# Last layer of an attention + experts kernel: products lag three groups over four banks, w_out split partly in the last expert tile, pauses filled with matmuls

**Trace summary.** The page is one execution under the profiler, slowest core; times in us unless marked ns, Lnnn a source line. Parts: engine busy times, 40 slices in busy tenths (PEclk is TensorE's granted clock), DMA queues, the critical chain, the costliest instruction groups (busy, mean ns, idle before and its releaser), DMA issues.

```text
span 896.0 us, 15085 instructions
## 1 busy us (share of the span) xinstructions
PE 831.0 (93%) x4728; PEld 737.3 (82%) x4729; DVE 482.6 (54%) x938; ACT 411.4 (46%) x748; POOL 486.0 (54%) x251
## 2 busy tenths in 40 slices
PE   7999999999999729999998999999937999999997
PEld 6899999999999727888886888888726888998896
DVE  6788788877887662322322322322225675575564
ACT  3777777777777511211111111211124565565544
POOL 8654466445656918889999998989141020000000
PEclk9999999999999958999999999999978999999999
DMA  4212111211150438685554554444233020000000
GB/s 129 61 41 80 40 40 40 66 52 40 40 161 10 157 102 279 236 301 180 184 176 137 179 176 154 160 143 170 89 104 143 1 71 16 21 1 0 36 1 36
DMA packets 51360, 90.74 MB, mean 101 GB/s; under 512 B 9280, under 2 KB 18496, under 8 KB 50816
## 3 DMA queue, kind: packets, MB, share of 16 engines
q1 hardware_dynamic: 39984, 65.29, 22.5%
q10 hardware_dynamic: 7904, 13.77, 4.5%
q0 software_dynamic: 3440, 11.27, 4.1%
HBM read 73.26 MB, written 17.06 MB: 101 GB/s over the span
## 4 chain that ended last, share of the span: by engine, by line
PE 85%; DVE 6%; ACT 3%; POOL 2%; issue 2%; DMA 1%; DVEq 0%; POOLq 0%; ACTq 0%
PE ps L1348 10%; PE ps L1350 10%; PE ps L1349 10%; PE ps L1210 5%; PE ps L1240 4%; PE ps L1256 4%; PE ps L1258 4%; PE ps L1257 4%; PE ps L1241 4%; PE ps L1450 3%; PE ps L1435 3%; PE ps L1437 3%; PE ps L1451 3%; PE ps L1436 3%; PE ps L1452 3%; PE ps L1201 3%
## 5 line engine op out<-in xcount | busy, mean ns | idle before, releaser
L561 POOL TENSOR_TENSOR W<-stage,W 128x2048 fp32r<-128x2048 f32 x36 | 165.4, 4596 | 2.7
L902 DVE TENSOR_REDUCE mx<-ps 128x1 f32<-128x384 f32 x225 | 119.4, 550 | 19.4 <-PE ps L1210 19.4
L558 POOL TENSOR_TENSOR W<-stage,zcol 128x2048 fp32r<-128x2048 f32 x34 | 122.4, 3600 | 9.5 <-PE ps L1350 9.1
L914 DVE TENSOR_TENSOR pl__76<-ps,ph 128x576 fp32r<-128x576 f32 x144 | 107.9, 749 | 35.4 <-ACT ps L700 35.4
L695 ACT ACTIVATE ph<-ps 128x576 fp32r<-128x576 f32 x144 | 93.9, 652 | 50.9 <-PE ps L1241 49.8
L700 ACT ACTIVATE ps<-ps 128x576 f32<-128x576 f32 x144 | 93.5, 649 | 0.0
L1348 PE MATMUL ps<-W,xh 128*128 x200 | 81.9, 409 | 5.6 <-POOL W L561 3.8
L760 ACT CAST hh<-ps 128x512 fp32r<-128x512 f32 x50 | 26.9, 590 | 131.1 <-PE ps L1387 131.1
L1256 PE MATMUL ps<-ph,vs 128*65 128x288 f32 x288 | 86.1, 299 | 0.4 <-ACT ot L667 0.4
L1258 PE MATMUL ps<-ph,vs 128*65 128x288 f32 x288 | 84.9, 295 | 0.0
L1257 PE MATMUL ps<-pl__76,vs 128*65 128x288 f32 x288 | 84.7, 294 | 0.0
(11 more groups left out here) (182 smaller groups left out, 1967.5 us busy)
## 6 DMA issues: line engine op xcount, KB each, us to landing
stage<-in_moe_w_dram SPq DMA_DIRECT2D x32, 1024.0 KB, 5.1
y_slots<-ys ACTq DMA_DIRECT2D x25, 256.0 KB, 2.0
x_slots<-ring SPq DMA_DIRECT2D x22, 256.0 KB, 3.4
xs<-x_slots ACTq DMA_DIRECT2D x22, 256.0 KB, 2.7
kn<-in_k_dram SPq DMA_DIRECT2D x16, 288.0 KB, 3.2
vn<-in_v_dram SPq DMA_DIRECT2D x16, 288.0 KB, 2.8
stage<-in_moe_w_in_dram SPq DMA_DIRECT2D x4, 1024.0 KB, 4.8
stage<-in_moe_w_out_dram SPq DMA_DIRECT2D x4, 1024.0 KB, 5.4
```

The lines of the kernel that those rows point to most:

```text
L558: pl.tensor_tensor(W[:, slot, 0, part], stage[:, j % 2, :], zcol[:, :].to_broadcast([P, WPIECE]), ALU.add).then_inc(wh_done, 1)
L561: pl.tensor_tensor(W[:, slot, 1, part], stage[:, j % 2, :], W[:, slot, 0, part].bitcast(F32), ALU.subtract).then_inc(w_ready, 1)
L902: ve.tensor_reduce(mx3[:, i:i + 1], ps[:, bank_of(hh, ("m", i)), 0:PIECE], AX_X, ALU.max).then_inc(m_ev, 1)
```

**Old kernel.**

| | us |
|---|---|
| time, median of 3 runs | 897.87 (896.73 to 898.87) |
| the profiled execution, its own time | 897.78 |
| its span in the profile | 896.0 |
| TensorE matmuls busy | 831.0 (93%) |
| VectorE busy | 482.6 (54%) |
| ScalarE busy | 411.4 (46%) |
| GpSimd busy | 486.0 (54%) |
| share of TensorE in the chain that ended last | 85% |
| mean granted clock of TensorE | 0.967 |

**Computes.**

```python
def _attn_ref(q, k, v):                      # q, k, v: 2 x 8 x 1152 x 64
    q_pool = q.reshape(B, H, S // 2, 2, D).mean(axis=3)
    scores = scale * np.matmul(q_pool, k.transpose(0, 1, 3, 2))
    scores = scores - np.max(scores, axis=-1, keepdims=True)
    attn = np.exp(scores)
    attn = attn / (np.sum(attn, axis=-1, keepdims=True) + 1e-09)
    return np.matmul(attn, v).astype(np.float32)

def _moe_ref(x, w_gate, w_noise, noise, w1, w2):     # x: 1152 x 512, 8 experts of 512 x 1024 x 512
    logits = x @ w_gate
    noise_scale = np.log1p(np.exp(x @ w_noise))
    noisy_logits = logits + noise_scale * noise
    top2 = np.argpartition(-noisy_logits, 2, axis=1)[:, :2]
    ...
            h = np.maximum(x[mask] @ w1[e], 0.0)
            out[mask] += top2_w[mask, k, None] * (h @ w2[e])

def _moe2_ref(x, w_in, w_out):               # w_in: 512 x 2048, w_out: 2048 x 512
    h = x @ w_in
    g = h * np.cos(h)
    return (g @ w_out).astype(np.float32)
```

**Change tried.** It does six things: (1) in the last layer the output's products come three groups after the hidden ones, and the hidden values rotate over four banks (3 to 6), so that the turned tokens have bank 7 alone; (2) pieces 0 and 1 of w_out are split while the last expert tile's second product runs, in the half of the slot that held w1, and pieces 2 and 3 in four halves at groups 2 to 5 of block 0; (3) each gather of a token's second row signals a semaphore of its own, so that scaling the first row waits for the first row alone; (4) output is stored and its banks are released one by one, by 128 tokens; (5) TensorE runs matmuls on old data, whose results nobody reads, after the last expert tile (38), after each of the first three turned token tiles (8) and in the first head's maxima (4 each); (6) in the first two heads the first scores come ahead of the group that stood before them.

```diff
...
 RING = 10
+HALF = 1024
+WARM_Y = 38
+WARM_F = 8
+LAG = 3
+HBANKS = 4
 NDIRECT = 3
...
 FIRST_BANK = {("n", 0): 6, ("n", 1): 7, TAIL: 1, ("k", 3): 0}
-WARM = 8
+WARM = 7
+WARM_M = 4
...
                 else:
-                    sp.wait_ge(gather_in2, 32)
+                    sp.wait_ge(second_in2, 16)
                     sp.wait_ge(ol_done, j - 1)
...
             for blk in range(NBLK):
-                sp.wait_ge(out_ev, BLK_T * (blk + 1))
-                sp.dma_start(out[blk * BLK:(blk + 1) * BLK, :].rearrange("(m p) n -> p m n", p=P), osb[:, :, :]
-                             ).then_inc(out_stored, 16)
-            sp.wait_ge(out_stored, 16 * NBLK)
+                for m in range(BLK_T):
+                    i = BLK_T * blk + m
+                    sp.wait_ge(out_ev, i + 1)
+                    sp.dma_start(out[i * P:(i + 1) * P, :], osb[:, m, :]).then_inc(out_stored, 16)
+            sp.wait_ge(out_stored, 16 * BLK_T * NBLK)
...
                         in_offset=bass.IndirectOffsetOnAxis(ap=pos2_u[:, i, n:n + 1], axis=0)
-                    ).then_inc(gather_in[i % BLK_T], 16)
+                    ).then_inc((gather_in, second_in)[n][i % BLK_T], 16)
...
-            def cycle(p, hh, main, prep, before, ahead=True):
+            def cycle(p, hh, main, prep, before, ahead=True, early=False):
...
                         o_move(p, hh - 2)
+                    first, second = (PLACES[j][0:0], PLACES[j][0:2]) if early and j == 0 else (PLACES[j][0:1], PLACES[j][1:2])
                     def moves(places):
...
-                    moves(PLACES[j][0:1])
+                    moves(first)
                     if main:
...
                                       scale=QK_SCALE).then_inc(ph_done, 1)
-                    moves(PLACES[j][1:2])
+                    moves(second)
                     if main:
...
             act.wait_ge(zeroed, FILLS)
-            cycle(0, 1, True, True, False)
-            cycle(0, 2, True, True, True)
+            cycle(0, 1, True, True, False, early=True)
+            cycle(0, 2, True, True, True, early=True)
             with act.Fori(1, NHEAD // 2 - 1) as p:
...
+            def high_out(j):
+
+                act.wait_ge(stage_in[j % 2], 16 * (2 * (E + 1) + j // 2 + 1))
+                sc.copy(W[:, 1, 0, j * WPIECE:(j + 1) * WPIECE], stage[:, j % 2, :]).then_inc(oh_done, 1)
+
+            def high_half(k):
+
+                j, part = divmod(k, 2)
+                act.wait_ge(stage_in[j], 16 * (2 * (E + 1) + 2))
+                at = 2 * WPIECE + k * HALF
+                sc.copy(W[:, 1, 0, at:at + HALF], stage[:, j, part * HALF:(part + 1) * HALF]).then_inc(oh_done, 1)
+
             def tile_steps(t, first=False, left=3, more=None, stored=0):
...
                     store_y(t - 1)
+                if left == 0:
+                    for j in range(2):
+                        high_out(j)
+                    sc.activation(sine[:, :], halfpi[:, :], ACT.Sin)
                 if left >= 1:
...
-                act.wait_ge(gather_in[i % BLK_T], 32 * (i // BLK_T + 1))
+                act.wait_ge(gather_in[i % BLK_T], 16 * (i // BLK_T + 1))
                 first = yg[:, i % BLK_T, 0, :]
...
                 sc.copy(fh[blk % 2][:, :, m * P:(m + 1) * P],
-                        ps[:, 6 + i % 2, :].rearrange("p (c n) -> p c n", c=DC)).then_inc(fh_ev, 1)
+                        ps[:, 7, :].rearrange("p (c n) -> p c n", c=DC)).then_inc(fh_ev, 1)
...
                 at_least(act, n_done, g)
-                sc.activation(ra[:, :], ps[:, 3 + g % 3, 0:BLK], ACT.Identity, scale=1.0 / (2 * pi),
+                sc.activation(ra[:, :], ps[:, 3 + g % HBANKS, 0:BLK], ACT.Identity, scale=1.0 / (2 * pi),
                               bias=roundc[:, 0:1]).then_inc(a_done, 1)
...
                     if m == 0:
-                        at_least(act, out_stored, 16 * blk)
+                        at_least(act, out_stored, 16 * BLK_T * blk)
                     sc.copy(osb[:, m, :], ps[:, m, :]).then_inc(out_ev, 1)
-            def high_out(j):
-
-                act.wait_ge(stage_in[j % 2], 16 * (2 * (E + 1) + j // 2 + 1))
-                sc.copy(W[:, 1, 0, j * WPIECE:(j + 1) * WPIECE], stage[:, j % 2, :]).then_inc(oh_done, 1)
-
-            high_out(0)
-            sc.activation(sine[:, :], halfpi[:, :], ACT.Sin)
             for step in TILE_STEPS:
...
                 blk, f = divmod(g, F2C)
-                if f == 2 and blk > 0:
+                if f == LAG and blk > 0:
                     block_end(blk - 1)
...
                 cos_of(g)
-                if blk == 0 and f in (1, 4, 7):
-                    high_out(1 + f // 3)
+                if blk == 0 and 2 <= f < 6:
+                    high_half(f - 2)
                 if blk + 1 < NBLK and 8 <= f < 8 + len(TILE_STEPS):
...
+            def low_out(j):
+
+                dve.wait_ge(oh_done, j + 1)
+                ve.tensor_tensor(W[:, 1, 1, j * WPIECE:(j + 1) * WPIECE], stage[:, j % 2, :],
+                                 W[:, 1, 0, j * WPIECE:(j + 1) * WPIECE].bitcast(F32), ALU.subtract).then_inc(ol_done, 1)
+
+            def low_half(k):
+
+                j, part = divmod(k, 2)
+                dve.wait_ge(oh_done, 2 + k + 1)
+                at = 2 * WPIECE + k * HALF
+                ve.tensor_tensor(W[:, 1, 1, at:at + HALF], stage[:, j, part * HALF:(part + 1) * HALF],
+                                 W[:, 1, 0, at:at + HALF].bitcast(F32), ALU.subtract).then_inc(ol_done, 1)
+
             def low_x(t):
...
                     low_x(t + 2)
+                if left == 0:
+                    dve.wait_ge(rt_loaded, 16)
+                    ve.tensor_copy(pos2_u[:, :, :], rt2[:, :, 0:2]).then_inc(rt2_done, 1)
+                    low_out(0)
                 move_y(t)
+                if left == 0:
+                    low_out(1)
...
-            dve.wait_ge(rt_loaded, 16)
-            ve.tensor_copy(pos2_u[:, :, :], rt2[:, :, 0:2]).then_inc(rt2_done, 1)
...
                 dve.wait_ge(xa_done, i + 1)
-                dve.wait_ge(gather_in[i % BLK_T], 32 * (i // BLK_T + 1))
+                dve.wait_ge(second_in[i % BLK_T], 16 * (i // BLK_T + 1))
                 first = yg[:, i % BLK_T, 0, :]
...
                 ve.tensor_tensor(fl[blk % 2][:, :, m * P:(m + 1) * P],
-                                 ps[:, 6 + i % 2, :].rearrange("p (c n) -> p c n", c=DC),
+                                 ps[:, 7, :].rearrange("p (c n) -> p c n", c=DC),
                                  fh[blk % 2][:, :, m * P:(m + 1) * P].bitcast(F32), ALU.subtract).then_inc(fl_ev, 1)
...
-            def low_out(j):
-
-                dve.wait_ge(oh_done, j + 1)
-                ve.tensor_tensor(W[:, 1, 1, j * WPIECE:(j + 1) * WPIECE], stage[:, j % 2, :],
-                                 W[:, 1, 0, j * WPIECE:(j + 1) * WPIECE].bitcast(F32), ALU.subtract).then_inc(ol_done, 1)
-
-            low_out(0)
             for step in TILE_STEPS:
...
                 blk, f = divmod(g, F2C)
-                hp = ps[:, 3 + g % 3, 0:BLK]
+                hp = ps[:, 3 + g % HBANKS, 0:BLK]
                 dve.wait_ge(a_done, g + 1)
...
                 ve.tensor_tensor(gg[:, f % 2, :], hp, cs[:, :], ALU.mult).then_inc(g_done, 1)
-                if blk == 0 and f in (1, 4, 7):
-                    low_out(1 + f // 3)
+                if blk == 0 and 2 <= f < 6:
+                    low_half(f - 2)
                 if blk + 1 < NBLK and 8 <= f < 8 + len(TILE_STEPS):
...
-            def cycle(p, hh, main, prep, before, av_before, ahead=True):
+            def cycle(p, hh, main, prep, before, av_before, ahead=True, early=False):
                 for j in range(KC):
+                    if early and j == 0:
+                        scores_t(p, hh, 0)
                     for n, slot in enumerate(PLACES[j]):
...
                                 turn_o(p, hh - 2)
-                        if n == 0 and main:
+                        if n == 0 and main and not (early and j == 0):
                             if j == 3:
...
                 last.then_inc(m0_done, 1)
+                for i in range(WARM_M if c > 0 else 0):
+                    pe.matmul(ps[:, 0, 0:PIECE], qat[:, 0, 0:P], kt[:, 0, 0:PIECE], start=True, stop=True)
             for i in range(2):
...
             pe.wait_ge(gate_in, 64)
-            cycle(0, 1, True, True, False, False)
-            cycle(0, 2, True, True, True, True)
+            cycle(0, 1, True, True, False, False, early=True)
+            cycle(0, 2, True, True, True, True, early=True)
             with pe.Fori(1, NHEAD // 2 - 1) as p:
...
                 pe.wait_ge(x2_done, i + 1)
-                at_least(pe, fl_ev, i - 1)
+                at_least(pe, fl_ev, i)
                 for c in range(DC):
-                    last = pe.transpose(ps[:, 6 + i % 2, c * P:(c + 1) * P], yg[:, i % BLK_T, 0, c * P:(c + 1) * P], ident[:, :])
```

(30 more changed lines are left out.)

**Effect.** The kernel now needs 1.5% less time.

The changed kernel takes 884.78 us (median of 4 runs, 882.67 to 885.45) against 897.69 us before: a ratio of 0.9852, 95% interval 0.9831 to 0.9872, or 11.5 to 15.2 us less. The forecast was 886.3 us. The profiled span went from 896.0 to 883.7 us.

A forecast was written before the change was run, and what follows sets the result against it. TensorE was taken to bound the last layer, losing time to idling and a slow clock. Savings of 1.4 + 1.0 + 5.6 + 1.8 + 1.3 + 0.5 = 11.6 us from 897.87 gave 886.3 us, range 882.0 to 891.5 us.

The forecast's parts named there:

- The waits in the blocks: Last layer: output products waited 7.0 us for low parts of g and 1.6 us for banks; 5.6 us saved, 3.0 us left.
- four halves in a row still run slower than TensorE, so I leave 3.0 us: Block 0 of the last layer: w_out low parts split in halves still delay the elementwise chain; 3.0 us of waits remain.
- the first products: Start of block 0, last layer: some nine hidden products at half clock, every 0.32 us, lose 1.4 us; old-data matmuls prevent it.
- the second fall: Inside the last layer's blocks: TensorE's clock of 0.91 over 680 to 700 us costs 1.8 us, to be regained.
- The pause: In front of block 0 of the last layer: 1.0 us saved by the shorter gather chain and faster turns together.
- the scaling: Before block 0: the last scaling of a gathered first row, 0.73 us, leaves the chain because that row lands earlier.
- the single bank: Before block 0: only one bank for turned tokens, which gives back part of the 0.73 us gained; no separate size.
- The store by banks: End of the kernel: 4.0 us of storing follow the last bank's copy; a third of the bytes should save 1.3 us.
- The first head: First slice, TensorE 7 tenths busy at 9 tenths clock: the changed order and matmuls may give 0.5 us.
- The way to slower: Before block 0: 62 old-data matmuls at fallen clock take 26.7 us in a 19 us pause; ends near 899 or 901 us.

**Why the prediction was right, with two terms mis-sized.**

The forecast was faster, 886.3 us in a range of 882.0 to 891.5; the time is 884.78 us (897.69 before). The main cause is that TensorE no longer stands still or slow inside the last layer's blocks. The stretch from the first hidden product to the last copied bank (the blocks) went from 217.99 to 206.36 us, 11.6 of the 15.1 us that the traces show from the last expert result on; the waits ahead of output products went from 8.7 to 1.0 us. Of the 11.6 us, 8.3 us come back when the lag of three groups with its fourth bank and the new places of the w_out split are undone together, all else kept.

- The waits in the blocks (forecast 5.6 us, 3.0 us of 8.6 left): right in kind, too small. 7.7 us went. The step that was mis-sized is "four halves in a row still run slower than TensorE, so I leave 3.0 us": the halves of the last two w_out pieces, split between the elementwise steps of block 0. The third group of lag carries nearly all of what they cost, and the largest wait of a lag of two isn't the split's at all: with two groups of lag and three banks alone put back it is 1.81 us at the first output product (1.80 us in the kernel before), and only 0.9 us fall among the halves. Lag put back alone costs 3.1 us of blocks, the split in its old places alone 4.2 us, both 8.3 us. So neither part is the cause by itself; lag and fourth bank were not tried apart. The 1.6 us for the output banks went by releasing them one by one; they stayed away with a lag of two.
- The clock (1.4 us for the first products, 1.8 us for the second fall): right. Without the filling matmuls the last layer is 1.9 to 2.3 us longer, 1.6 us of it in the blocks, and the clock is at half for the first products. The second fall has another cause than a lack of filling: it stayed with the filling alone added to the old kernel (granted clock 0.66 over 685 to 690 us), was absent with everything but the filling, and came back with the waits when lag and split were both undone (0.91 and 0.87 in windows of 5 and 10 us, 1.8 us lost), and also behind a wait of 2.37 us with the split alone undone. It is a second price of the waits.
- The pause, from the copy of the last expert result to the first hidden product (1.0 us forecast; it went from 18.61 to 16.64 us): too small, and the missing part is the largest. GpSimd's first gather takes 0.96 us instead of 2.60 us, 1.64 us less, because VectorE's subtractions of the first two w_out pieces now end before it starts instead of the first one running beside it; with the split alone put back in its old places the gather took 2.63 us again and the pause was 2.17 us longer. The prediction looked at what the split does to the elementwise chain and not at what runs beside it. What it said of the scaling (0.73 us off the chain) and the single bank (part of that given back) holds: with one semaphore for both gathers the pause is 0.5 to 0.9 us longer, and with two banks and fewer filling matmuls it is 0.6 to 1.0 us shorter (15.98 and 16.05 us in two kernels, against 16.64 and 17.03 us in two traces of the changed one).
- The store by banks (1.3 us): right. From the last copy to the end it is 2.48 us instead of 3.99 us, and 4.00 us with one store for each block put back.
- The first head (0.5 us): open. The weight split behind the attention starts at 296.94 us on average in eight traces with the new head and at 297.42 us in five with the old one, with a spread of 1.8 and 1.3 us. That agrees with the forecast and doesn't show it.
- The way to slower, filling matmuls at half clock that hold back real work, did not happen, since they start right behind full work at full clock. A small form of it is real: added alone to the old kernel, where the slow gather leaves 2.95 us between the first 38 of them and the first turned tile, the clock fell and the pause grew from 18.61 to 19.34 us. With the split alone in its old places it was 2.43 us, and the clock fell to half there too; so the filling keeps the clock up only together with the early split. The old kernel with the filling alone gained 0.15% (ratio 0.9985, 0.9972 to 0.9999).

The terms don't all close. Of the 11.6 us in the blocks, 7.7 us are waits and about 3.1 us clock (1.4 us in the first products, which ran at half clock from 674.0 to 676.5 us and a little on, and 1.7 us in the second fall, by the granted clock of 0.83 over 690 to 700 us of the kernel before); some 0.8 us stay unassigned. And the last layer's 15.1 us are more than the 12.9 us between the medians, and than the 11.1 us that the forecast had for it (11.6 us without the first head). Ahead of it the changed kernel's first trace was 2.8 us behind; a second trace of the same kernel was not (655.59 us against 655.41 us until the last expert result), so that was no cost of the change. In that second comparison, on another chip, the medians are 897.90 and 883.20 us, 14.7 us apart, as are the last layers of its trace and of the kernel before. So that the forecast lies within 1.5 us of the measured 884.78 us is in part luck: its terms were 3.6 to 4.0 us too small, and some 2 us of that don't show between the medians, which the spread of the part ahead can account for.

**What to carry to other kernels.**

Where an in-order engine feeds an elementwise chain that feeds it back, put the extra work of the chain where the feeding engine has slack, and look for the group by which the chain must have caught up: here moving the four halves moved a wait of 1.0 us into one of 1.6 us, and only moving that deadline by two groups removed it (206.3 to 204.6 us of blocks). Waits of some 2 us can cost twice, once as such and once by the clock that falls behind them (1.7 us here). Filling matmuls repair only the clock, some 2 us here, and they must reach close to the next real work: with 2.95 and 2.43 us between them the clock fell, with 0.76 us (the changed kernel) and 1.41 us (one semaphore for both gathers) it stayed full.

**What the runs showed of the hardware that was not expected.**

A gather issued by GpSimd took 0.94 to 0.98 us on its engine, but longer when it had begun inside a VectorE operation with two inputs in SBUF, 0.09 us or more after its start. In the kernel before, the subtraction of a w_out piece (two tensors of 128x2048) ran from 657.76 to 660.05 us and the first gather from 658.28 to 660.88 us: it ended 0.83 us after the subtraction. Shorter operations do the same, the addition of the two gathered rows (second trace of the changed kernel) and a step of the elementwise chain (first trace):

```profile
663.30 0.75 DVE L1153 SCALAR_TENSOR_TENSOR yg<-yg,rt 128x512 f32<-128x512 f32 x1 [5.52 <-DMA yg<-y_slots,pos_u]
663.47 1.41 POOL L641 DMA_INDIRECT yg<-y_slots,pos_u  x1 [0.30 <-issue]
...
715.27 0.56 DVE L1181 SCALAR_TENSOR_TENSOR rt__139<-rn,rt 128x384 f32<-128x384 f32 x1
715.36 1.29 POOL L641 DMA_INDIRECT yg<-y_slots,pos_u  x1 [39.60 <-PE ps L1459]
```

The gathers end 0.83 and 0.82 us after them. In the thirteen traces 52 of the 234 gathers in the last layer took 1.01 to 2.63 us; every one had begun 0.09 to 0.56 us after the start of such an operation, and ended 0.81 to 0.84 us after its end. The 28 that began inside a VectorE operation with one input in PSUM took 0.94 to 0.95 us. The Trainium skill, page "SBUF — State Buffer", section "SBUF: two separate sides", says that the port pair VectorE and GpSimd share is an exclusive lock, held for the whole instruction, also by a VectorE operation with two SBUF inputs against a GpSimd operation that reads SBUF. By that rule, the trace agrees for a gather that comes second. The other way round it doesn't show a lock for the whole instruction: additions that began inside a gather took 0.75 us as always, and four that began 0.05 to 0.08 us before one took 0.78 to 0.81 us.

This may be part of why the pause varies: in the first trace of the changed kernel none of the first nine gathers was held up and it is 16.64 us, in the second three took 1.41, 1.01 and 1.38 us and it is 17.03 us. But with one store for each block two took 1.44 and 1.05 us, and it is 16.66 us.

TensorE's clock went to half not only in the long pause but behind waits of some 2 us amid work: at 690.6 us of the kernel before, behind 1.80 and 2.34 us with 4.4 us of work between; behind a single one of 2.37 us with the old split alone; behind one of 1.80 us with the filling alone added to the old kernel. With lag 2 alone it stayed full behind one of 1.81 us. The length of the last wait doesn't decide it; what does, these runs don't show.

The same expert stage ended up to 5.2 us apart in thirteen traces (654.35 to 659.54 us). Stretches that begin at an event behind it repeat better: the blocks took 206.3 to 206.4 us in five traces of kernels that are alike in them, and the pause 16.64 to 17.03 us in four. So a difference of 1 us in the blocks is clear, and one of some 0.4 us in the pause, from one trace each, isn't.
